# Gate and value products of the last layer in blocks of two, seven products for eight on two thirds of the inner dimension

## The diff under test

Two token blocks (a unit, `u`) are now handled together. For the first two of the three chunks of the inner dimension, gate and value of the two blocks are a product of 2 x 2 tiles, made by Strassen's algorithm in Winograd's form: seven tile products for eight, with sums of weight tiles (`comb`, by GpSimd), sums of token tiles (`x_sums`, by VectorE) and sums of results (`u2`, `u3`, `g1`, `v1`, `v0`, by VectorE and one by GpSimd). The third chunk is made as before, four tile products. So a slice has 11 tile products of three passes, 33 matmuls of 512 columns, for two blocks. PSUM has four tiles `A` to `D` for it, and ScalarE takes copies of two of them on the way (`a_snap`, `c_snap`). The first block's output tiles are made slice by slice, one slice later. The second block's activations are kept for all twelve slices, and its output is made behind the twelfth slice, from `w_ff_out` loaded once more in four slices of three. The split weights no longer stay in SBUF: each of the three units loads and splits all sixteen slices again, over three landing buffers and two split buffers. The hardware loop over blocks is gone. The core of the diff:

```diff
+            for s in range(UNITS * SLICES):
+                load_slice(s)
...
+            def combine(s):
+                gate = gate_number(s)
+                land = raw_f[:, s % FFS, :]
+                val0, val1 = land[:, 0:P], land[:, P:2 * P]
+                gate0, gate1 = land[:, KC * P:KC * P + P], land[:, KC * P + P:KC * P + 2 * P]
+                pool.wait_ge(f_in[s % FFS], in_due(s))
+                wait(pool, f_split, s)
+                pool.tensor_tensor(comb[:, 0, :], val0, val1, ALU.add).then_inc(comb_made, 1)
+                pool.tensor_tensor(comb[:, 2, :], gate0, val0, ALU.subtract).then_inc(comb_made, 1)
+                pool.wait_ge(comb_made, COMBS * gate + 1)
+                pool.tensor_tensor(comb[:, 1, :], comb[:, 0, :], gate0, ALU.subtract).then_inc(comb_made, 1)
+                pool.wait_ge(comb_made, COMBS * gate + 3)
+                pool.tensor_tensor(comb[:, 3, :], gate1, comb[:, 1, :], ALU.subtract).then_inc(comb_made, 1)
+            def lo_gates(s):
+                pool.wait_ge(f_hi_made, hi_due(s) + 2)
+                pool.tensor_tensor(wg_lo[s % 2][:, 0:GATES * P], raw_f[:, s % FFS, P:2 * KC * P],
+                                   wg_hi[s % 2][:, 0:GATES * P].bitcast(F32), ALU.subtract).then_inc(f_lo_part, 1)
...
+            def add_e(i):
+                pool.wait_ge(u3_made, i + 1)
+                pool.wait_ge(c_snapped, i + 1)
+                pool.tensor_tensor(u3[:], u3[:], c_snap[:], ALU.add).then_inc(e_made, 1)
...
+            for u in range(UNITS):
+                for f in range(FC2):
+                    s = SLICES * u + f
+                    if f + 1 < FC2:
+                        combine(s + 1)
+                        lo_comb(s + 1)
+                        lo_gates(s + 1)
+                        add_e(FC2 * u + f)
+                        lo_wo(s + 1)
+                    else:
+                        add_e(FC2 * u + f)
+                        lo_out(s + 1)
+                    if u and f < 2:
+                        for t in range(2 * f, 2 * f + 2):
+                            store_out(2 * u - 1, t)
+                s = SLICES * u + FC2
+                if not u:
+                    pool.wait_ge(tokens_in, 16)
+                lo_out(s + 1)
+                lo_out(s + 2)
                 for t in range(BT):
-                    store_out(m, t)
+                    store_out(2 * u, t)
+                lo_out(s + 3)
+                if u + 1 < UNITS:
+                    combine(s + 4)
+                    lo_comb(s + 4)
+                    lo_gates(s + 4)
+                    lo_wo(s + 4)
+            for t in range(BT):
+                store_out(NB - 1, t)
...
+            def x_sums(u):
+                first = 2 * BN * u
+                x0, x1 = y_all[:, 0, first:first + 2 * BN], y_all[:, 1, first:first + 2 * BN]
+                wait(dve, gv_mm, STEPS_GV * FC2 * u)
+                wait(dve, v1_made, FC2 * u)
+                wait(dve, v0_made, FC2 * u)
+                dve.tensor_tensor(a_snap[:], x0[:, BN:2 * BN], x0[:, 0:BN], ALU.subtract).then_inc(t_made, 1)
+                dve.tensor_tensor(u3[:], x1[:, BN:2 * BN], x0[:, BN:2 * BN], ALU.subtract).then_inc(t_made, 1)
+                dve.wait_ge(t_made, 4 * u + 1)
+                dve.tensor_tensor(u2[:], x1[:, BN:2 * BN], a_snap[:], ALU.subtract).then_inc(t_made, 1)
+                dve.wait_ge(t_made, 4 * u + 3)
+                dve.tensor_tensor(c_snap[:], x1[:, 0:BN], u2[:], ALU.subtract).then_inc(t_made, 1)
...
+            def gate_val_steps(u, f):
+                i = u * FC2 + f
+                s_a, s_b, s_c, s_d = (tile_bank(u, n)[:] for n in (A_, B_, C_, D_))
+                if f == 0:
+                    dve.wait_ge(xc_lo_made, 9 * (u + 1))
+                dve.wait_ge(gv_mm, STEPS_GV * i + 2)
+                dve.wait_ge(a_snapped, i + 1)
+                wait(dve, g1_made, i)
+                dve.tensor_tensor(u2[:], s_b, a_snap[:], ALU.add).then_inc(u2_made, 1)
+                dve.wait_ge(gv_mm, STEPS_GV * i + 5)
+                wait(dve, v1_made, i)
+                dve.tensor_tensor(u3[:], s_b, a_snap[:], ALU.add).then_inc(u3_made, 1)
+                dve.wait_ge(gv_mm, STEPS_GV * i + 6)
+                dve.wait_ge(u2_made, i + 1)
+                wait(dve, silu1_made, i)
+                dve.tensor_tensor(g1[:], s_c, u2[:], ALU.add).then_inc(g1_made, 1)
+                dve.wait_ge(gv_mm, STEPS_GV * i + 7)
+                dve.wait_ge(e_made, i + 1)
+                wait(dve, act1_hi_made, i)
+                wait(dve, act1_lo_made, i)
+                dve.tensor_tensor(v1[:], s_d, u3[:], ALU.add).then_inc(v1_made, 1)
+                dve.wait_ge(v1_made, i + 1)
+                dve.wait_ge(silu1_made, i + 1)
+                dve.tensor_tensor(v1[:], v1[:], silu1[:], ALU.mult).then_inc(act1_made, 1)
+                dve.wait_ge(gv_mm, STEPS_GV * i + 8)
+                wait(dve, act0_hi_made, i)
+                wait(dve, act0_lo_made, i)
+                dve.tensor_tensor(v0[:], s_b, a_snap[:], ALU.add).then_inc(v0_made, 1)
+                dve.wait_ge(v0_made, i + 1)
+                dve.wait_ge(silu0_made, i + 1)
+                dve.tensor_tensor(v0[:], v0[:], silu0[:], ALU.mult).then_inc(act0_made, 1)
+                dve.wait_ge(act1_hi_made, i + 1)
+                dve.tensor_tensor(act1_lo[:, f, :], v1[:], act1_hi[:, f, :].bitcast(F32),
+                                  ALU.subtract).then_inc(act1_lo_made, 1)
+                dve.wait_ge(act0_hi_made, i + 1)
+                dve.tensor_tensor(act0_lo[:, f % 2, :], v0[:], act0_hi[:, f % 2, :].bitcast(F32),
+                                  ALU.subtract).then_inc(act0_lo_made, 1)
+            for u in range(UNITS):
                 for f in range(FC2):
-                    act_steps(m, f)
-                    if not at_end(m, NB - 1) and f in PAIR_AT:
-                        pair_lo(m + 1, PAIR_AT.index(f))
+                    gate_val_steps(u, f)
...
+            def hi_gates(s):
+                act_e.wait_ge(f_in[s % FFS], in_due(s))
+                wait_slice_used(act_e, s - 2)
+                act_e.copy(wg_hi[s % 2][:, 0:GATES * P], raw_f[:, s % FFS, P:2 * KC * P]).then_inc(f_hi_made, 1)
...
+            def gate_val_steps(u, f):
+                i = u * FC2 + f
+                s = SLICES * u + f
+                more = f + 1 < FC2
+                if f == 0:
+                    act_e.wait_ge(xc_lo_made, 9 * (u + 1))
+                act_e.wait_ge(gv_mm, STEPS_GV * i + 1)
+                wait(act_e, v0_made, i)
+                act_e.copy(a_snap[:], tile_bank(u, A_)[:]).then_inc(a_snapped, 1)
+                if u and f == 0:
+                    for t in range(2):
+                        out_tile(2 * u - 1, t)
+                if more:
+                    hi_comb(s + 1)
+                act_e.wait_ge(gv_mm, STEPS_GV * i + 3)
+                wait(act_e, e_made, i)
+                act_e.copy(c_snap[:], tile_bank(u, C_)[:]).then_inc(c_snapped, 1)
+                if more:
+                    hi_gates(s + 1)
+                else:
+                    hi_out(s + 1)
+                act_e.wait_ge(gv_mm, STEPS_GV * i + 4)
+                wait(act_e, act0_made, i)
+                act_e.activation(silu0[:], tile_bank(u, A_)[:], ACT.Silu).then_inc(silu0_made, 1)
+                if more:
+                    hi_wo(s + 1)
+                if u and f == 0:
+                    for t in range(2, BT):
+                        out_tile(2 * u - 1, t)
+                act_e.wait_ge(g1_made, i + 1)
+                wait(act_e, act1_made, i)
+                act_e.activation(silu1[:], g1[:], ACT.Silu).then_inc(silu1_made, 1)
+                act_e.wait_ge(act1_made, i + 1)
+                wait(act_e, out1_tiles, BT * u)
+                act_e.copy(act1_hi[:, f, :], v1[:]).then_inc(act1_hi_made, 1)
+                act_e.wait_ge(act0_made, i + 1)
+                wait(act_e, out0_mm, i - 1)
+                act_e.copy(act0_hi[:, f % 2, :], v0[:]).then_inc(act0_hi_made, 1)
+            act_e.wait_ge(down_mm, FC1 * (end + 1))
+            for u in range(UNITS):
+                for f in range(FC2):
+                    gate_val_steps(u, f)
+                s = SLICES * u + FC2
+                more = u + 1 < UNITS
+                hi_out(s + 1)
+                if more:
+                    if u == 0:
+                        act_e.wait_ge(y_copied_act, (KC - 1) * (end + 1))
+                        act_e.wait_ge(y_copied_dve, end + 1)
...
+            def product(ps, s, w_at, x_at, first):
+                at = slice(w_at * P, (w_at + 1) * P)
+                hi, lo = wg_hi[s % 2][:, at], wg_lo[s % 2][:, at]
+                pe.matmul(ps[:], hi, xc[:, x_at, X_HI], start=first, stop=False, skip_group_check=True)
+                pe.matmul(ps[:], hi, xc[:, x_at, X_LO], start=False, stop=False, skip_group_check=True)
```

(218 more changed lines are left out.)

253 lines of the change are left out of this document (136 added, 117 removed).

## What the kernel has to compute

```python
# 4 x 8 heads, 768 steps of 48: 3072 tokens of 384 values
for t in range(S):                                   # attention with a decaying state
    cur = einsum('bhd,bhe->bhde', u * k[t], v[t])
    y[t] = einsum('bhd,bhde->bhe', r[t], state + cur)
    state = w * state + einsum('bhd,bhe->bhde', k[t], v[t])
for e in range(E):                                   # 8 experts, one for each token, 1024 hidden
    h = maximum(x[mask] @ w1[e], 0)
    out[mask] = gate_w[mask] * eom[mask, e] * (h @ w2[e])
g = x @ w_gate                                       # last layer: 384 -> 1536 -> 384
silu = g * (1 / (1 + exp(-g)))
val = x @ w_val
return (silu * val) @ w_out
```

## The kernel as it stood

| | |
|---|---|
| times of three runs | 847.75, 842.96, 849.6 us (median 847.75) |
| span of the profiled execution | 847.1 us (its own time isn't listed apart from the three) |
| busy: PE, DVE, ACT, POOL | 97%, 34%, 33%, 32% of the span |
| chain of waits: share of PE | 92% |
| HBM read, written | 51.76 MB, 14.59 MB |

### One profiled run, no edit

How to read it: one execution, slowest core, us unless ns; L and a number is a source line. 1 busy time by engine, 2 the same in 40 slices (tenths; PEclk the granted TensorE clock), 3 DMA queues, 4 the chain that set the end, 5 groups by cost and what they waited for, 6 DMA issues and landing times.

```text
span 847.1 us, 16997 instructions
## 1 busy us (share of the span) xinstructions
PE 823.9 (97%) x6528; PEld 748.1 (88%) x6528; DVE 290.2 (34%) x569; ACT 279.6 (33%) x560; POOL 270.8 (32%) x209
## 2 busy tenths in 40 slices
PE   7999997999999999999999999999999999999996
PEld 6888886989999999998888888888888888888885
DVE  6787886422222222222222213222222221231211
ACT  1555444234444444444332222222221222122211
POOL 5888775145545554554430100010010001001001
PEclk9999999899999999999999999999999999999999
DMA  8786661556556655553400100000000001000001
GB/s 189 165 190 142 152 160 58 151 168 173 143 137 175 172 142 134 146 147 96 98 1 1 39 0 1 0 37 0 0 37 0 0 0 37 0 1 37 1 1 38
DMA packets 138905, 67.10 MB, mean 79 GB/s; under 512 B 86245, under 2 KB 136549, under 8 KB 138853
## 3 DMA queue, kind: packets, MB, share of 16 engines
q1 hardware_dynamic: 135560, 56.59, 27.0%
q0 software_dynamic: 3072, 9.45, 3.0%
q10 hardware_dynamic: 221, 0.32, 0.1%
HBM read 51.76 MB, written 14.59 MB: 78 GB/s over the span
## 4 chain that ended last, share of the span: by engine, by line
PE 92%; DVE 2%; DMA 2%; issue 1%; POOL 1%; SPq 1%; another core or an unknown queue 0%; ACT 0%; POOLq 0%; DVEq 0%
PE bank L1207 14%; PE bank L1205 14%; PE bank L1206 14%; PE y_banks L1206 6%; PE y_banks L1207 6%; PE s_banks L1205 6%; PE y_banks L1205 6%; PE s_banks L1207 6%; PE s_banks L1206 6%; PE s_banks L1146 3%; PE y_banks L1181 3%; DMA xg<-x_sorted 1%; PE bank L1114 1%; PE bank L1093 1%; PE y_banks L1160 1%
## 5 line engine op out<-in xcount | busy, mean ns | idle before, releaser
L559 POOL TENSOR_TENSOR w_lo<-raw,w_hi 128x768 fp32r<-128x768 f32 x64 | 117.9, 1842 | 118.5 <-ACT w_hi L940 114.5
L612 POOL DMA_INDIRECT out_dram<-o_out,sorted_token x24 | 23.5, 980 | 379.9 <-ACT o_out L1062 375.0
L1056 ACT CAST act_hi<-act 128x512 fp32r<-128x512 f32 x72 | 44.7, 621 | 158.1 <-DVE act L911 158.1
L874 DVE SCALAR_TENSOR_TENSOR h_lo<-bank,h_hi 128x416 fp32r<-128x416 f32 x64 | 37.9, 592 | 148.4 <-ACT h_hi L1003 148.4
L1003 ACT ACTIVATE h_hi<-bank 128x416 fp32r<-128x416 f32 x64 | 33.1, 518 | 127.5 <-PE bank L1207 127.5
L911 DVE TENSOR_TENSOR act<-silu,bank 128x512 f32<-128x512 f32 x36 | 24.8, 688 | 144.2 <-PE bank L1207 140.7
L911 DVE TENSOR_TENSOR act<-silu,y_banks 128x512 f32<-128x512 f32 x36 | 24.8, 688 | 139.6 <-PE y_banks L1207 132.5
L1207 PE MATMUL bank<-xT_hi,w_lo 128*128 (+1 forms) x192 | 67.6, 352 | 0.0
L1205 PE MATMUL bank<-xT_hi,w_hi 128*128 (+1 forms) x192 | 67.5, 352 | 0.0
L1206 PE MATMUL bank<-xT_lo,w_hi 128*128 (+1 forms) x192 | 67.2, 350 | 0.0
L913 DVE TENSOR_TENSOR act_lo<-act,act_hi 128x512 fp32r<-128x512 f32 x72 | 49.8, 692 | 49.5 <-ACT act_hi L1056 46.0
(11 more groups left out here) (219 smaller groups left out, 1937.4 us busy)
## 6 DMA issues: line engine op xcount, KB each, us to landing
raw<-in_moe_w_dram SPq DMA_DIRECT2D x128, 192.0 KB, 2.8
x_sorted<-zeros SPq DMA_DIRECT2D x8, 625.6 KB
k_in<-in_k_dram SPq DMA_DIRECT2D x24, 192.0 KB
r_in<-in_r_dram SPq DMA_DIRECT2D x24, 192.0 KB
v_in<-in_v_dram SPq DMA_DIRECT2D x24, 192.0 KB
xg<-x_sorted SPq DMA_DIRECT2D x7, 625.6 KB
raw<-in_moe_w_gate_dram SPq DMA_DIRECT2D x12, 192.0 KB, 2.6
raw<-in_moe_w_val_dram SPq DMA_DIRECT2D x12, 192.0 KB, 2.9
```

The costliest lines, as they stand in the source:

```text
L559: pool.tensor_tensor(w_lo[:, f, :], raw[:, f % RAW, 0:WC], w_hi[:, f, :].bitcast(F32), ALU.subtract).then_inc(w_split, 1)
L874: dve.scalar_tensor_tensor(h_lo[:, f % 4, :], bank[f % 2][:, 0:W], 0.0, h_hi[:, f % 4, :].bitcast(F32), ALU.max, ALU.subtract).then_inc(h_ ...
L1056: act_e.copy(act_hi[:, f % (OUT_LAG + 1), :], act[:, par, :]).then_inc(act_hi_made, 1)
```

## On the chip

Change in run time: -1.7%.

The changed kernel takes 831.76 us (median; 830.03 to 833.53), the kernel before 846.69 us beside it; the ratio is 0.9828, with a 95% interval of 0.9803 to 0.9853. That is 14.9 us less, inside the range of 820 to 836, and 7.8 us above the 824 of the likeliest case.

What follows compares the result with a forecast made beforehand. TensorE was taken to bound the last layer. From 847.75 us, 24.6 us of removed matmuls came off and 1 us for the layer's start and seams was added: 824 us, 8 times in 10 within 820 to 836.

Steps and rivals of the forecast that it cites:

- the likeliest case: Whole kernel: the forecast's single most likely time, 824 us, within a range of 820 to 836 held 8 times in 10.
- The tail behind the last matmul: End of the last layer, after TensorE's final matmul: forecast to stay as it is.
- a matmul taken away is time taken away: Last layer, TensorE busy 60.00 of 60 us: 3 x 0.228 = 0.68 us saved per slice pair, 24.6 us in all.
- the new work fits in a step of 9.6 us: Two-block slice step: VectorE 6.2 us, ScalarE about 5.5, GpSimd about 6.5; none fills the step.
- the longest chain: Within a step: GpSimd's sum, v1, silu1's product, v0, its product, high part, next a_snap; about 1 us to spare.
- the ends of units are covered by the second block's output: Unit ends: 27 us of output hides splitting of weights and token tiles; 1 us taken off for layer start and seams.
- The strongest way to the other side: GpSimd's sum waits behind low parts, TensorE stands 1 us in 36 steps: 859 us; slower by over 1%: 0.07.

## Afterwards

### Why the prediction was right, and where it was too hopeful

**Main cause.** The kernel became faster, from 846.7 to 831.8 us (ratio 0.9828, 0.9803 to 0.9853), because TensorE bounds the last layer and runs 108 matmuls of 512 columns less there, 0.228 us each, 24.6 us. With one product of each step issued twice, so that only that saving was undone, the kernel took 852.6 us, 0.8% slower than before. The rest of the change costs time. The gain was 14.9 us and not the forecast 23.6, because TensorE stood still for 10.9 us where units begin and end. The layer went from 449.4 to 436.1 us, 13.3 us; the sum 24.6 - 10.9 gives 13.7, and the other matmuls, whose distances were very slightly longer than before, make up the 0.4 us between the two. The tail behind the last matmul, which was to stay as it was, is 0.8 us shorter. That 831.8 us lies within the forecast 820 to 836 is owed to the room of that range: its likeliest value, 824, was 7.8 us off, for one term of the sum.

**That a matmul taken away is time taken away, 0.228 us each: right.** Output matmuls kept their 2.1 us for twelve, and TensorE was busy 50.00 of 50 us in the middle of a unit. With the 108 matmuls back the layer took 19.9 us more, about the 24.6 less the 5.0 us by which the standstills shrank.

**That the new work fits in a step of 9.6 us, with the longest chain about 1 us to spare: right in the middle of a unit.** No step there waits, and ScalarE's `a_snap` (its copy of tile A), the end of that chain, had 1.25 us to spare. GpSimd has more to do than reckoned, 41 of 50 us, about 8 us a step against the 6.5 forecast: its sums of 128 columns take 0.46 us alone and 0.73 to 0.94 beside VectorE, where the forecast leaves 0.4 us for each.

**That the ends of units are covered by the second block's output, with 1 us allowed for the layer's start and all seams: the step that failed.** This term of the sum measured 10.9 us. The 27 us of output do cover the splitting of the next unit's tokens and weights for its first step, as said. But the chain of a step was priced once, and its slack of 1 us taken as good everywhere, also where no output matmuls stand between two steps and where other work stands in the engines' order. Three places have another order (v0 is the first block's value tile, which VectorE makes from a PSUM tile that TensorE then uses again; `c_snap` is ScalarE's copy of tile C):

1. Steps 0 and 1 of a unit follow each other with no output matmuls in between, since the output lags one step. VectorE ends v0 0.9 us behind TensorE's last gate or value matmul of a step, and ScalarE its last high part 2.3 us behind, and that shows: 4.2 us in three units. In the second and third unit v0 is 0.7 us later still, since VectorE waits there for GpSimd's sum; why that is late was read from the trace only in part and not tested. With 12 output-sized matmuls put between the two steps, 6.3 us of work in all, the layer grew by 1.1 us only.
2. GpSimd's stores of the unit before, two of 1.0 to 1.3 us ahead of the weight sums of the next slice, made those late; ScalarE's order has their high part ahead of c_snap, on which TensorE waits: four times about 1.07 us, 4.3 us. One store a step, behind the sums, brought the layer from 436.1 to 431.7 us and the kernel to 828.7 us.
3. In the last step of a unit GpSimd's low part of 1152 columns, 2.69 us, kept VectorE from its product of two SBUF inputs, which took 2.38 us instead of 0.69; v0 came late: 2.4 us in three units. With the low part cut in three the product took 0.71 us, but the low part itself came last and the layer still took 435.5 us; with it made early, beside the spread stores, the layer took 429.0 us and the kernel 826.4 us, in 0.974 of the time before (0.9698 to 0.9781). In that last kernel only the first place is left, 4.0 us.

**The strongest way to the other side, GpSimd's sum late behind other work and 1 us of standstill in each of 36 steps: it didn't come.** Its chain shows in two steps only, the first of the second and third unit, where VectorE waited 0.81 us for that sum and v0 came 0.7 us later. The waits for `c_snap` run over another chain, which the forecast didn't have: GpSimd's stores, its weight sums, ScalarE's high part, `c_snap`.

How the waits of steps 0 and 1 might be filled with useful work wasn't tried.

### What to carry to other kernels

When a change takes work from the bounding engine and gives it to the others, price the middle of the loop by distances of starts, and then walk the chain again at each place with another order: first step, last step, and the step into which stores or copies of the unit before fall. Put into an in-order engine's stream first what the bounding engine waits for, and side work (stores, splits for later) where that engine is idle. A freer bottleneck shows the others' lag: with 0.68 us more in each step the same seams cost 5.9 instead of 10.9 us.

### What the runs showed of the hardware

A VectorE operation with both inputs in SBUF and a GpSimd operation on SBUF hold each other up, and the profile shows it as a longer duration and not as a wait. From the view by tile of the changed kernel (durations in ns, min/median/max): a sum with one input from PSUM, the product with both in SBUF, the low part with both in SBUF; then one of GpSimd's weight sums:

```profile
L1093 DVE TENSOR_TENSOR v<-bank,u x36: 690/692/693, 394.2 to 792.4; 128x512 f32<-128x512 f32 x36
L1096 DVE TENSOR_TENSOR v<-v,silu x36: 693/710/2375, 394.9 to 793.1; 128x512 f32<-128x512 f32 x36
...
L1105 DVE TENSOR_TENSOR act_lo<-v,act_hi x36: 683/950/956, 396.8 to 796.7; 128x512 fp32r<-128x512 f32 x36
```

```profile
L690 POOL TENSOR_TENSOR comb<-comb,raw_f x34: 446/937/953, 396.3 to 775.1; 128x128 f32<-128x128 f32 x34
```

The same 512 columns take 690 to 693 ns with one input from PSUM in all 36 cases, and up to 2375 ns with both in SBUF; GpSimd's 128 columns go from 446 to 953 ns. Which of the two pays changed with the cut of GpSimd's work: whole, its low part took 2.69 us and VectorE's product 2.38; in three pieces the product took 0.71 us and the pieces 3.86 us together, where another operation of 384 columns took 1.03. The Trainium skill, page "SBUF — State Buffer", section "Who interferes with whom", states this as a rule: a VectorE instruction with two SBUF inputs contends with a GpSimd instruction that reads SBUF, the contention is an exclusive lock, and issue order decides who blocks. The traces agree in the main: a product of 0.69 us that began 1.83 us before GpSimd's operation ended was done 0.55 us behind that end, as if only 0.14 us of it had run meanwhile. With GpSimd's operation moved away it took 0.69 us. I had priced GpSimd and VectorE as if they were independent.
